# Mixing in twelve super-steps of two steps, wide stationary columns in part of the first transform, x of batch 0 in eight transfers

### What is the reference?

```python
X = np.fft.rfft(x, axis=1)                      # x: (2, 3008, 256)
Yr = Xr @ w_r - Xi @ w_i + b_r
Yi = Xr @ w_i + Xi @ w_r + b_i
Y = soft_threshold(Yr, 0.01) + 1j * soft_threshold(Yi, 0.01)
x = np.fft.irfft(Y, n=3008, axis=1).reshape(6016, 256)
h = x @ moe_w_in;  x = (h * cos(h)) @ moe_w_out       # 256 -> 2048 -> 256
h = x @ moe2_w_in; y = (h * clip(h + 3, 0, 6) / 6) @ moe2_w_out
```

### What does the change do?

Two steps of mixing form a super-step, of which there are 12. Its second transform fills two whole banks, and each of the copies, sums and low parts behind it is one instruction for both steps; the sum of the first product and the bias goes to `y` in place of `z`, the ramps and sign tables have four buffers, and the product of each step has a bank of its own. Rounds 8 and 9 stand behind the first `dft2`, rounds 10 and 11 in super-step 0, 12 and 13 in 1, 14 in 2 and 15 in 3. Rounds 2 to 9 take 128 columns of x as stationary data in one matmul, where there were two of 64. x of batch 0 comes in eight transfers of one round each, with waits that keep three in flight, and the weights of mixing, f and the constants are issued in another order. Ten of the 16 weight chunks of the first feed-forward layer are loaded and rounded during mixing (11 before), six behind it.

```diff
-X_RANGES = ((0, 1), (1, 2), (2, 4), (4, 6), (6, 7), (7, 8)), ((0, 2), (2, 4), (4, 6), (6, 8))
-F_SPLIT, F_PARTS = 19, ((0, 4), (4, 10), (10, 19), (19, 24))
+X_RANGES = tuple((t, t + 1) for t in range(ROUNDS)), ((0, 2), (2, 4), (4, 6), (6, 8))
+AHEAD = 3
+WIDE = range(2, 10)
+F_SPLIT, F_PARTS = 23, ((0, 4), (4, 12), (12, 23), (23, 24))
...
+SUPERS = MIX // 2
+FIRST_ROUNDS, STEP_ROUNDS = (8, 9), {0: (10, 11), 1: (12, 13), 2: (14,), 3: (15,)}
+ROUND_BANKS = {8: (4, 5), 9: (6, 7), 10: (4, 5), 11: (6, 7), 12: (4, 5), 13: (2, 6), 14: (2, 6), 15: (2, 6)}
+ROUND_AFTER = {8: 8, 9: 8, 10: 9, 11: 10, 12: 12, 13: 12, 14: 14, 15: 15}
+MIX_AFTER = {0: (8, 12), 1: (14, 14), 2: (15, 15), 3: (16, 16)}
...
-        x_shape = [P, ROUNDS, DC, RCH * N2]
+        x_shape = [P, ROUNDS, RCH, DC * N2]
...
-            for i in range(3):
+            for i in range(AHEAD):
                 load_x(0, i)
-            sp.dma_start(wraw[:, 0:2, :, :], w_mix).then_inc(w_in, 16)
-            load_x(0, 3)
+            for i in range(AHEAD, ROUNDS):
+                sp.wait_ge(x_in[0][i - AHEAD], 16)
+                load_x(0, i)
+                if i == 5:
+                    sp.wait_ge(x_in[0][i - AHEAD + 1], 16)
+                    sp.dma_start(wraw[:, 0:2, :, :], w_mix).then_inc(w_in, 16)
+            sp.wait_ge(x_in[0][5], 16)
             load_f(0)
-            for i in range(4, 6):
-                sp.wait_ge(x_in[0][i - 2], 16)
-                load_x(0, i)
-            sp.wait_ge(x_in[0][4], 16)
+            sp.wait_ge(w_in, 16)
+            load_f(1)
+            sp.wait_ge(x_in[0][6], 16)
+            load_x(1, 0)
+            sp.wait_ge(x_in[0][7], 16)
             sp.dma_start(consts[:, :], cst).then_inc(consts_in, 16)
-            sp.wait_ge(x_in[0][5], 16)
-            load_f(1)
-            load_x(1, 0)
             sp.wait_ge(f_in[1], 16)
             load_x(1, 1)
             sp.wait_ge(x_in[1][0], 16)
             load_f(2)
...
+            for m in range(SUPERS):
+                if m >= 2:
+                    write_pair(m - 2)
+                if m >= 3:
+                    read_pair(m - 3)
+                if m + 4 < MIXED_CH:
+                    load_w1(W_ORDER[m + 4])
...
+            read_pair(SUPERS - 3)
+            sp.wait_ge(mixed, MIX)
+            for j in range(MIXED_CH, MIXED_CH + 2):
+                load_w1(j)
+            write_pair(SUPERS - 2)
+            for j in range(MIXED_CH + 2, MIXED_CH + 4):
+                load_w1(j)
+            read_pair(SUPERS - 2)
+            write_pair(SUPERS - 1)
+            for j in range(MIXED_CH + 4, NWCH):
+                load_w1(j)
             for pair in range(2):
                 spill(pair)
-            read_v(LAST)
+            read_pair(SUPERS - 1)
...
+                        if n in WIDE:
+                            mm = pe.matmul(bank[:, round_bank(n, half), m * 2 * K1:(m + 1) * 2 * K1],
+                                           xt[b][rows, t, m, :], c1s[rows, :], start=True, stop=True)
+                            if m == RCH - 1:
+                                mm.then_inc(dft1_done[half], DC)
+                            continue
...
+            def dft2(m):
+                for i in f_parts(m):
+                    pe.wait_ge(f_in[i], 16)
+                if m >= 1:
+                    pe.wait_ge(sx_ready, m)
+                    pe.wait_ge(xrl_ready, m)
+                for step in range(2):
+                    b, k = mixing(2 * m + step)
+                    for e in range(2):
+                        for part in range(2):
+                            for c in range(DC):
+                                o = (bank[:, c, step * 4 * N2:(step + 1) * 4 * N2]
+                                     .rearrange("p (q e k) -> p e q k", q=2, e=2)[:, e, :, :])
+                                mm = pe.matmul(o, u[c * N2:(c + 1) * N2, b, 2 * k + e, part, :], f_of(2 * k + e, c, part),
+                                               start=(part == 0), stop=(part == 1))
+                                if step == 1 and e == 1 and part == 1:
+                                    mm.then_inc(dft2_done, 1)
...
+                if m in MIX_AFTER:
+                    pe.wait_ge(u_act, MIX_AFTER[m][0])
+                    pe.wait_ge(u_dve, MIX_AFTER[m][0])
+                for step in range(2):
...
+                for step in range(2):
+                    if m >= 1:
+                        pe.wait_ge(z_ready, 2 * m - 1 + step)
+                    if m in MIX_AFTER and step == 1:
+                        pe.wait_ge(u_act, MIX_AFTER[m][1])
+                        pe.wait_ge(u_dve, MIX_AFTER[m][1])
+                    for part, w, q in ((0, 2, 1), (1, 1, 0)):
+                        o = bank[:, PB_BANK[step], part * DIM:(part + 1) * DIM]
...
+                pe.wait_ge(it_ready, 2 * m + 2)
+                pe.wait_ge(ysh_ready, 2 * m + 2)
+                pe.wait_ge(ysl_ready, 2 * m + 2)
+                if m >= 1:
+                    pe.wait_ge(v_ready, m)
...
             dft2(0)
-            for i in range(MIX):
-                if i + 1 == KP:
+            for n in FIRST_ROUNDS:
+                dft1(n)
+            for m in range(SUPERS):
+                if m + 1 == SUPERS // 2:
                     pe.wait_ge(u_act, 2 * ROUNDS)
                     pe.wait_ge(u_dve, 2 * ROUNDS)
-                if i + 1 < MIX:
-                    dft2(i + 1)
-                if i >= 2:
-                    idft2(i - 2)
-                if 1 <= i <= ROUNDS:
-                    dft1(ROUNDS + i - 1)
-                mix(i)
-            idft2(LAST - 1)
+                if m + 1 < SUPERS:
+                    dft2(m + 1)
+                for n in STEP_ROUNDS.get(m, ()):
+                    if n >= 13:
+                        pe.wait_ge(pa_taken, m)
+                    dft1(n)
+                if m >= 2:
+                    idft2(m - 2)
+                mix(m)
             pe.wait_ge(c2_in, 16 * 2)
             pe.wait_ge(v_in[0], 16 * KP)
             unit_idft1(0)
...
+            idft2(SUPERS - 2)
             unit_idft1(1)
-            pe.wait_ge(pa_taken, MIX)
+            pe.wait_ge(pa_taken, SUPERS)
             unit_idft1(2)
-            pe.wait_ge(z_ready, MIX)
+            pe.wait_ge(z_ready, LAST)
             for i in range(3, 5):
                 unit_idft1(i)
-            idft2(LAST)
+            idft2(SUPERS - 1)
...
+            def copy_xr(m):
+                act.wait_ge(dft2_done, DC * (m + 1))
+                if m >= 2:
+                    act.wait_ge(mixed, 2 * (m - 1))
+                act.activation(sx[m % 2][:, :, :, :],
+                               bank[:, 0:2, :].rearrange("p c (s q n) -> p c s q n", s=2, q=2)[:, :, :, 0, :],
+                               ACT.Copy).then_inc(xr_ready, 1)
...
+            for m in range(SUPERS):
+                if m >= 1:
+                    take_mix_ramp(2 * m - 2)
+                    take_mix_ramp(2 * m - 1)
+                if m + 1 < SUPERS:
+                    copy_xr(m + 1)
+                    x_high(m + 1)
+                for n in STEP_ROUNDS.get(m, ()):
+                    copy_u(n)
+                if m >= 1:
+                    ys_high(2 * m - 2)
+                    ys_high(2 * m - 1)
+                if m + 1 < SUPERS:
+                    sx_high(m + 1)
+                if m >= 2:
+                    copy_v(m - 2)
+                if 1 <= m <= MIXED_CH:
+                    weights_hi(2 * (m - 1), 2)
...
+            def take_pa(m):
+                dve.wait_ge(pa_done, m + 1)
+                dve.tensor_tensor(y[:, 2 * m:2 * m + 2, :, :],
+                                  bank[:, PA_BANK, :].rearrange("p (s n) -> p s n", s=2).unsqueeze(2)
+                                  .to_broadcast([P, 2, 2, DIM]),
+                                  bias.unsqueeze(1).to_broadcast([P, 2, 2, DIM]), ALU.add).then_inc(pa_taken, 1)
...
+            for m in range(SUPERS):
+                if m >= 1:
+                    take_z(2 * m - 1)
+                    sign_table(2 * m - 2)
+                    threshold(2 * m - 2)
+                    sign_table(2 * m - 1)
+                    threshold(2 * m - 1)
+                if m + 1 < SUPERS:
+                    sum_x(m + 1)
+                for n in STEP_ROUNDS.get(m, ()):
+                    copy_u(n)
+                if m + 1 < SUPERS:
+                    x_low_mix(m + 1)
+                take_pa(m)
+                take_z(2 * m)
```

More of the change, by code:

```diff
@@ L60 @@
 HALF_CH = WCH // 2
-W_ORDER = [*range(3, 11), *range(3), *range(11, NWCH)]
-W_MIXING = 2 * 11
+W_ORDER = [*range(3, 10), *range(3), *range(10, NWCH)]
+MIXED_CH = 10
+W_MIXING = 2 * MIXED_CH
 PCOLS = WCOLS // PAIRS
@@ L140, in mixer_program @@
         idle = Region(xh_at).place("idle", [P, 2 * P], fp32)
[L141 to L144, removed]
+        xrh, xrl, sx, sxl, sxh = [None] * 2, [None] * 2, [None] * 2, [None] * 2, [None] * 2
+        slots = w, Region(w1_at + (WCOLS + MIXED_CH * WCH) * 4)
```

(164 more changed lines are left out.)

109 lines of the change are left out of this document (48 added, 61 removed).

### What does the profiler show before the change?

One profiled execution on the slowest core, in us unless ns is written; L12 is line 12 of the kernel. 1 busy time (PEld: TensorE's weight loads), 2 busy tenths in 40 slices (PEclk: granted clock), 3 DMA queues, 4 the chain that ended last, 5 costly groups with the idle time before them and its releaser, 6 DMA issues.

```text
span 1133.3 us, 19018 instructions
## 1 busy us (share of the span) xinstructions
PE 1120.1 (99%) x6694; PEld 956.3 (84%) x6694; DVE 791.5 (70%) x1129; ACT 856.0 (76%) x1472; POOL 772.1 (68%) x646
## 2 busy tenths in 40 slices
PE   6999999999999999999999999999999999999998
PEld 6999999888888888888888888888888888888898
DVE  2678857788888888888888877755555555555544
ACT  2567767779888888889898988677667677677664
POOL 1456687867868768668678999857558558557454
PEclk6999999999999999999999999999999999999999
DMA  8754454010020020010121210100200200200100
GB/s 279 258 161 142 139 203 163 14 57 1 1 75 1 1 75 1 10 66 1 38 70 43 93 57 1 45 31 1 75 1 1 75 1 1 71 1 1 38 1 33
DMA packets 34837, 65.79 MB, mean 58 GB/s; under 512 B 3224, under 2 KB 13720, under 8 KB 34504
## 3 DMA queue, kind: packets, MB, share of 16 engines
q1 hardware_dynamic: 34600, 64.56, 16.9%
q10 hardware_dynamic: 144, 0.02, 0.0%
HBM read 40.20 MB, written 24.48 MB: 57 GB/s over the span
## 4 chain that ended last, share of the span: by engine, by line
PE 95%; DMA 3%; DVE 1%; SPq 0%; ACT 0%; POOL 0%; issue 0%; DVEq 0%
PE banks L765 42%; PE banks L743 37%; PE banks L701 3%; PE banks L721 3%; DMA xt<-in_x 2%; PE banks L605 2%; PE banks L672 2%; PE banks L658 1%; PE banks L637 1%; PE banks L638 1%; PE banks L640 1%; PE banks L620 1%; DMA w<-in_w_ff 1%; PE banks L587 1%; PE banks L624 0%; PE banks L621 0%
## 5 line engine op out<-in xcount | busy, mean ns | idle before, releaser
L1653 POOL TENSOR_TENSOR gb_lo<-gb,gbh 128x512 fp32r<-128x512 f32 (+1 forms) x352 | 467.1, 1338 | 262.2 <-ACT gbh L1139 259.5
L1139 ACT ACTIVATE gbh<-gb 128x512 fp32r<-128x512 f32 (+1 forms) x352 | 218.7, 621 | 72.0 <-DVE gb L1389 59.0
L765 PE MATMUL banks<-gb_lo,w1h 128*128 128x512 f32 (+1 forms) x704 | 272.4, 387 | 0.0
L765 PE MATMUL banks<-gbh,w_lo 128*128 128x512 f32 (+1 forms) x704 | 272.4, 387 | 0.0
L765 PE MATMUL banks<-gbh,w1h 128*128 128x512 f32 (+1 forms) x704 | 272.4, 387 | 0.0
L1389 DVE SCALAR_TENSOR_TENSOR gb<-gb,banks 128x512 f32<-128x512 f32 (+1 forms) x144 | 96.8, 672 | 134.6 <-ACT gb L1132 134.6
L765 PEld LDWEIGHTS banks<-gbh,w_lo 128*128 128x128 f32 x704 | 132.2, 188 | 25.9
L765 PEld LDWEIGHTS banks<-gb_lo,w1h 128*128 128x128 f32 x704 | 132.2, 188 | 25.9
L765 PEld LDWEIGHTS banks<-gbh,w1h 128*128 128x128 f32 x704 | 132.2, 188 | 25.8
L1126 ACT ACTIVATE gb<-gb,half_pi 128x512 f32<-128x512 f32 x160 | 115.2, 720 | 33.8 <-DVE gb L1376 33.1
L743 PE MATMUL banks<-th,sh 128*128 128x512 f32 (+1 forms) x352 | 136.4, 388 | 0.0
(11 more groups left out here) (136 smaller groups left out, 2114.3 us busy)
## 6 DMA issues: line engine op xcount, KB each, us to landing
t<-x_spill SPq DMA_DIRECT2D x20, 512.0 KB, 4.8
w<-in_w_ff SPq DMA_DIRECT2D x32, 256.0 KB, 3.8
v<-y_spill SPq DMA_DIRECT2D x24, 260.0 KB
xt<-in_x SPq DMA_DIRECT2D x6, 1024.0 KB, 7.5
y_spill<-y SPq DMA_DIRECT2D x24, 256.0 KB, 2.1
x_spill<-yt SPq DMA_DIRECT2D x10, 512.0 KB, 3.5
out_y<-yt SPq DMA_DIRECT2D x10, 512.0 KB, 3.5
x_spill<-xs SPq DMA_DIRECT2D x10, 470.0 KB, 3.7
```

The lines of the kernel that those rows point to most:

```text
L765: mm = pe.matmul(bank[:, y_bank(tile) + c, 0:w], wt[:, at:at + P], a[:, 0:w], start=(p == 0 and e == 0 and n == 0), stop=(p == PAIRS - 1 a ...
L1139: act.activation(gbh[n % RING_H][:, 0:w], gb[n % RING_G][:, 0:w], ACT.Copy).then_inc(b_gh, 1)
L1653: pool.tensor_tensor(gbl[n % RING_G][:, 0:w], gb[n % RING_G][:, 0:w], gbh[n % RING_H][:, 0:w].bitcast(fp32), ALU.subtract).then_inc(b_gl, 1)
```

### What were the times without the change?

| | before |
|---|---|
| median of the times | 1136.13 us (1135.9 to 1138.26) |
| the profiled execution | 1135.18 us, span 1133.3 us |
| mean granted TensorE clock | 0.989 of full speed |
| busy: PE, ACT, DVE, POOL | 1120.1, 856.0, 791.5, 772.1 us |
| share of PE in the chain that ended last | 95% |
| share of DMA in that chain | 3% |

### What was predicted before the run?

TensorE was taken to have no idle time from about 44 us, so only the stretch ahead of 34 us could move: 1136.1 - 2.5 - 2 - 1 + 1 = 1131.6 us, range 1128.5 to 1136.

### Did it help?

Run time went up by 0.87%.

The changed kernel takes 1146.61 us (median of 4 runs, 1144.55 to 1148.24), against 1136.14 before: a ratio of 1.0087 with a 95% interval from 1.0067 to 1.0106, so it is slower by 0.9%: 9.9 us by the ratio, 10.5 us between the two medians. In the profiled execution (1147.28 us) the span is 1145.1 us against 1133.3, PE is busy for 1131.5 us and the mean granted clock is 0.982.

What follows compares the result with a forecast made beforehand.

Steps and rivals of the forecast that it cites:

- Half as many loads, each twice as wide, probably take the same time: First transform's rounds: 128 stationary columns instead of 64 should change nothing; a round adds 1.08 us to a mixing step.
- Equal transfers, three in flight, give back 2.5 us of the head: Head: x of batch 0 in eight equal transfers should return about half of TensorE's 2.5 and 2.3 us waits, 2.5 us.
- Rounds 8 and 9 fill the wait for the first low parts: Before the mixing: these rounds fill a 2.9 us wait if batch 1's first transfer has landed, gaining 2 us.
- The clock comes back a little earlier: Head: fewer gaps from 10 us on return TensorE to 2.4 GHz a little before 32.8 us, gaining 1 us.
- 1 us is lost in the last chain: Pipeline filling and mixing to batch 1's transposed data: longer super-steps and six queued weight chunks cost 1 us.
- The strongest way to the other side: Mixing and last chain: wide rounds and waiting for batch 1 prolong 1.2 GHz, plus a stall; 1138.5 us; slower had chance 0.10.
- Super-steps buy nothing on TensorE: Mixing: two steps per super-step keep every matmul, so other engines' fuller instructions gain nothing; eight steps cost 33.18 us.

### Why was the prediction wrong?

The forecast was 1131.6 us, faster with a chance of 0.72; measured were 1146.61 us, slower by 0.87% (0.67% to 1.06%). The main cause is the first transform's matmuls with 128 stationary columns (wide rounds; narrow ones have 64). Put alone into the kernel before, in rounds 2 to 9 and with the layout of x that they need, they cost 7.4 us of 1135.6 (ratio 1.0064, 1.0049 to 1.0079), and in the six rounds ahead of the mixing alone 5.4 us. The second cause is the chain of transfers behind the last mixing (y is written to memory and read back transposed as v), which lets TensorE wait for 4.43 us. With a quarter of the bytes in the six weight chunks beside it the changed kernel took 1143.1 us, and with narrow rounds as well 1139.0. Narrow rounds alone brought it to 1144.6, a gain that is not clear of the noise.

- *Half as many loads, each twice as wide, probably take the same time.* This step failed. A round took 1.08 us with 64 columns and 1.72 with 128 at 2.4 GHz, and 1.8 and 3.5 at 1.2 GHz. That is 34 ns for a matmul with 64 columns and 108 ns for one with 128, so merging two did not leave the time as it was but raised it by 60%. The trace shows how: narrow matmuls run four side by side, one in each quarter of the array, and such a group starts every 58 ns; wide ones run two side by side, and a group starts every 111 ns, while a round is 16 groups in either form. The price of 1.08 was read from the old form and carried over to a new one, with a "probably" in place of a row. The Trainium skill (TensorE: Matmul & The Clock Gate, LDWEIGHTS) states that a load takes its columns divided by 1.2 in ns, whatever the contraction. As an estimate that is 53 ns for 64 columns and 107 for 128, and the groups' distances of 58 and 111 ns at 2.4 GHz agree with it.
- *Equal transfers, three in flight, give back 2.5 us of the head.* They gave nothing that can be measured (0.9993, 0.9984 to 1.0003, with these transfers alone in the kernel before). The wait for x fell from 2.5 to 0.5 us, and the waits without a semaphore rose from 2.3 to 4.9. Ahead of the first dft2 (the second transform) they stand at matmul instruction 209, 336 or 463 in every profile with narrow rounds there, 127 apart. Each of 17 such waits ended 1.2 to 1.6 us after a 16 KB packet of the instruction queue had landed, so TensorE waited for the next block of its own program. That the transfers of x make the block late is likely but not shown: the DMA engines were 72% to 100% busy in all but one of these waits, yet the packets took only 0.9 to 1.6 us, but for one of 2.3. The Trainium skill (Runtime: NRT & Kernel Launch, Instruction fetch mechanics) says that engines fetch their program by DMA in blocks of 256 instructions, or 16 KiB; the packets and the distance of 127 matmuls with their 127 loads agree.
- *This is also why undoing the main cause in the changed kernel brought only 2 us.* With narrow rounds a round needs twice the instructions. The changed kernel with narrow rounds stood for 8.4 us in such waits, 7.3 of them ahead of the first dft2, which came at 27.97 us instead of 25.75. With wide rounds it had none of these waits. The wait for v stayed as well, at 4.6 us.
- *Rounds 8 and 9 fill the wait for the first low parts.* They did: the wait of 2.9 us is gone. But four rounds now stand ahead of the first mixing, and most of that work ran at 1.2 GHz. The first mixing starts at 43.3 us instead of 30.3. At 2.4 GHz the work moved ahead of it (two steps of dft2 and four narrow rounds, 2 x 1.09 + 4 x 1.08) is only 6.5 of the 13 us.
- *The clock comes back a little earlier.* It came back at 45 us instead of 32.8. TensorE was busy nearly without a gap from 11 us on, and in the profiled execution that did not bring it back: it rose only when the first mixing had begun, as it had before. This is not fixed by the code. With the same head and a quarter of the bytes in the late chunks it came back at 32.1 us, fell again at 35.6 and came back at 39.0. With narrow rounds in the changed kernel it came back at 31.2 and 33.4 us in two profiles and at 28.3 in a third, and fell again in each.
- *1 us is lost in the last chain.* The term was right in kind and far too small: 4.43 us of waiting for v, and 3.0 us more because the clock fell in that wait (6.71 us for work that takes 3.7). The bytes of the six weight chunks lengthened the two writes and the read by 3.1 us (17.2 us with them, 14.2 with a quarter of them, in one profile of each). The rest of the chain's length stays with quarter-size chunks too. It probably goes with writing and reading two steps at a time, which no run undid.
- *The strongest way to the other side: 1.2 GHz for another 10 us, which costs 5 us, and a stall of 2 us in the last chain.* Both happened: the clock stayed low 12 us longer, and the chain stalled for 4.43 us. But even this way ended at 1138.5 us, 8 us short of the measured time, as it gave the wide rounds no work of their own; they were to delay only the clock. No wait for batch 1 came (0.3 us in all for x).
- *Super-steps buy nothing on TensorE.* They bought a little: 31.60 us for eight steps instead of 33.18, 0.2 us a step, as an estimate 4.7 us over 24 steps. The likely reason, not tested, is that TensorE changes half as often between kinds of matmul. With the super-steps, narrow rounds, the old transfers and quarter-size chunks the kernel took 1137.5 us, 1.0010 of before (0.9995 to 1.0025). So a gain of this size was given back there too, part of it in the last chain: its profile, one of its slower executions, still waits 3.0 us for v.

Of the two profiles' 11.8 us, 6.5 are lost by the start of the first mixing, 2.0 in three waits of the mixing for copies of the last rounds' results, which the prediction did not have, and 7.4 in the last chain, while 4.7 are won in the steps: 11.2. The medians, each kernel taken against the runs of before beside it, give 7.4 us for the wide rounds, -0.5 for the transfers, 2.9 for the bytes of the chunks and 1.0 for the rest: 10.8, where 10.5 lie between the medians of the changed kernel and of before. That the sums come so near is partly luck: the 2.9 is not clear of the noise, and the parts are not independent, as narrow rounds meet the waits without a semaphore that wide ones avoid.

### What carries over to other kernels?

Small matmuls that share the array in quarters can lose by being merged: price the new shape from a row of that shape and at the clock of its stretch, above all where it is the work that ends the head. Count instructions too: where many short ones run beside dense transfers, an engine can wait for its own program (8.4 us here), and the profile names no semaphore for it. A stage that runs into a write and a read back should have the DMA engines to itself at that point; here writes of 2.1 us became pairs of 4.5 to 5.5 us, and 4.6 to 6.7 with six more transfers of 256 KB beside them, and an idle TensorE pays a second time by its clock. Work moved ahead to fill a gap has to be cheap there: at half clock, and in front of the stage that it delays, it costs twice.

### What did the runs show of the hardware?

- The listed granted clock can read 1.00 while TensorE runs at its lower level. In the execution with wide rounds in the head and in those with narrow rounds and the new transfers, durations were doubled (3.66 us for two narrow rounds, 2.08 us for a dft2 that takes 1.16 at 2.4 GHz). There the trace has no record of the clock ahead of 31.2 to 40.1 us, and the view shows 1.00 until the first record. The thirteen runs of the kernel before beside them, listed at 0.988 to 1.000, all took 1135.3 to 1137.0 us.
- A small matmul with 47 rows, 128 stationary columns and 48 moving ones takes 1.72 us / 16 = 108 ns at 2.4 GHz; one with 64 stationary columns takes 1.08 us / 32 = 34 ns in the same stage. The wide ones start in pairs every 111 ns, the narrow ones in fours every 58 ns.
- With narrow rounds TensorE stopped at distances of 127 matmul instructions, or twice or three times that, for 0.3 to 3.3 us. The 17 waits of six profiles ended 1.2 to 1.6 us after a 16 KB packet of the instruction queue had landed.
- A wait of 4.4 us on TensorE went with a clock of 0.50 for 6.8 us in the midst of a kernel, from its last microsecond on; one of 3.0 us at the same place went with 3.4 us of it (32 instructions in 5.46 us behind it). Waits of 1.5 and 1.7 us there did not (3.83 us for the 32). In the mixing a wait of 1.4 us was followed by a fall of the clock for 3.4 us in two profiles (at 49 and 53 us), and by none in three others of the same stage.
